# Block products in runs of four and three, second step's weights on GpSimd, epsilon on ACT

### Which function is being tuned?

```python
def _attn_ref(q, k, v, centroids):          # 2 batches x 8 heads, 768 x 64
    ...                                      # q_assign, k_assign: nearest of 16 centroids
    mask = q_assign[:, :, :, None] == k_assign[:, :, None, :]
    scores = np.where(mask, scale * np.matmul(q, k.transpose(0, 1, 3, 2)), -1000000000.0)
    attn = np.exp(scores - np.max(scores, axis=-1, keepdims=True))
    attn = attn / (np.sum(attn, axis=-1, keepdims=True) + 1e-09)
    return np.matmul(attn, v)

def _moe_ref(x, w_in, w_out):                # 1536 tokens, 512 -> 2048 -> 512
    h = x @ w_in
    return (np.maximum(h, 0.0) + np.log1p(np.exp(-np.abs(h)))) @ w_out

def _moe2_ref(x, w_in, w_out):
    h = x @ w_in
    return (h * np.clip(h + 3.0, 0.0, 6.0) / 6.0) @ w_out

x = attention output as (1536, 512); out = _moe2_ref(_moe_ref(x))
```

### What was edited?

The second product's units, which stood one, two or three after almost every block product, stand in two groups: half of them after the fourth block product and half after the seventh. In the first step the C21 sum is moved ahead of two hidden values and the first low part on VectorE. The second step's `w_in` weights are loaded, rounded and completed by GpSimd within the last attention head, as the first step's are in the head before it, and ACT's four copies for them go. The first two `w_out` tiles are split in those heads too. The last scaled pair of the attention output moves from GpSimd's pass for step 0 to that for step 1. The epsilon on the row sums is added by an ACT operation at the end of each head instead of a VectorE operation in the next.

```diff
--- before.py
+++ after.py
@@ -452,6 +452,12 @@
                     load_v(n + 2)
                 if n and n + 1 < NH:
                     place_onehots(n + 1)
+                if n == NH - 2:
+                    sp.wait_ge(sims, 2 * NH)
+                    sp.wait_ge(qk_lo_ready[0], NH // 2)
+                    sp.wait_ge(qk_lo_ready[1], NH // 2)
+                    load_w_in(1, 0)
+                    load_w_in(1, 1)
                 if n:
                     inverses_in(n - 1)
                     move_output(n - 1)
@@ -459,11 +465,6 @@
                     load_w_in(0, n - NH + 6)
                 if n in (NH - 4, NH - 3):
                     load_w_out(n - NH + 4)
-                if n >= NH - 2:
-                    sp.wait_ge(sims, 2 * NH)
-                    sp.wait_ge(qk_lo_ready[0], NH // 2)
-                    sp.wait_ge(qk_lo_ready[1], NH // 2)
-                    load_w_in(1, n - NH + 2)
                 if n + 2 < NH:
                     place_q(sp, n + 2)
                     place_k(sp, n + 2)
@@ -651,22 +652,25 @@
                 pool.tensor_tensor(w_out_lo[q % 3][:, :], w_out_raw[:, q % 2], w_out_hi[q % 3][:, :].bitcast(f32), ALU.subtract).then_inc(w_out_ready, 1)
 
 
-            def a0_high(part):
+            def first_high(k, part):
 
                 if part == 3:
-                    pool.tensor_copy(a_hi[0][:, 6], s3_buf[:, :, :]).then_inc(a_hi_ready, 1)
+                    pool.tensor_copy(a_hi[k][:, 6], s3_buf[:, :, :]).then_inc(a_hi_ready, 1)
                 else:
-                    pool.wait_ge(a_sum, 2 * part)
-                    pool.tensor_copy(a_hi[0][:, 2 * part:2 * part + 2], w_in_raw[0][:, part % 2]).then_inc(a_hi_ready, 1)
-
-            def first_weights():
-                a_first_sums(0)
-                a0_high(0)
-                a_low(0, 0)
-                a_last_sums(0)
+                    pool.wait_ge(a_sum, 4 * k + 2 * part)
+                    pool.tensor_copy(a_hi[k][:, 2 * part:2 * part + 2], w_in_raw[k][:, part % 2]).then_inc(a_hi_ready, 1)
+
+            def first_weights(k):
+                if k == 1:
+                    pool.wait_ge(parts_moved[0], parts_done(NH - 2))
+                    pool.wait_ge(parts_moved[1], parts_done(NH - 1))
+                a_first_sums(k)
+                first_high(k, 0)
+                a_low(k, 0)
+                a_last_sums(k)
                 for part in (1, 2, 3):
-                    a0_high(part)
-                    a_low(0, part)
+                    first_high(k, part)
+                    a_low(k, part)
 
             def first_w_out(q):
 
@@ -722,12 +726,11 @@
                     v_split(n + 1)
                 if 6 <= n < 14:
                     b0_head(n)
-                if n == NH - 2:
-                    first_weights()
-            first_w_out(0)
-            first_w_out(1)
-
-            for k in range(LAST_STEP):
+                if n >= NH - 2:
+                    first_weights(n - NH + 2)
+                    first_w_out(n - NH + 2)
+
+            for k in range(1, LAST_STEP):
                 e, step = k // STEPS, k % STEPS
                 if k + 1 < LAST_STEP:
                     a_first_sums(k + 1)
@@ -736,12 +739,11 @@
                 if k + 1 < LAST_STEP:
                     a_low(k + 1, 0)
                     a_last_sums(k + 1)
-                if k:
-                    w_out_low(2 * k)
+                w_out_low(2 * k)
                 if k + 1 < LAST_STEP:
                     for part in (1, 2, 3):
                         a_low(k + 1, part)
-                if k == 0:
+                if k == 1:
                     x_sum(PAIRS - 1)
                     x_scaled(PAIRS - 1)
                 if e + 1 < BLOCKS:
@@ -850,6 +852,9 @@
                     if g + 2 < TILES:
                         exps(g + 2)
                     high(n, u + 2)
+                    if q == 2:
+                        act.wait_ge(exp_ready, NT * (n + 1))
+                        act.activation(row_sum[:, n % 2], row_sum[:, n % 2], ACT.Copy, bias=EPS_SUM).then_inc(sum_step, 1)
 
             def tile_wait(k, m):
 
@@ -892,8 +897,10 @@
             def a_high(k, part):
 
                 act.wait_ge(w_in[k % 2], 32 * (k // 2 + 1))
-                if part == 0 and k >= 2:
+                if part == 0:
                     act.wait_ge(products, N_PRODUCTS * (k - 1))
+                    if k == 2:
+                        act.wait_ge(a_ready, 2 * A_PARTS)
                 if part == 3:
                     act.activation(a_hi[k % 2][:, 6], s3_buf[:, :, :], ACT.Copy).then_inc(a_hi_ready, 1)
                 else:
@@ -904,6 +911,8 @@
             def w_out_high(q):
 
                 act.wait_ge(w_out[q % 2], 16 * (q // 2 + 1))
+                if q == 2:
+                    act.wait_ge(w_out_ready, 2)
                 if q >= 3:
                     act.wait_ge(second_done, q - 2)
                 act.activation(w_out_hi[q % 3][:, :], w_out_raw[:, q % 2], ACT.Copy).then_inc(w_out_hi_ready, 1)
@@ -911,7 +920,7 @@
             def b_high(e, i):
 
                 if e == 1:
-                    act.wait_ge(x_f_ready, PAIRS)
+                    act.wait_ge(x_f_ready, PAIRS - (B_NEEDS[i] == 0 and B_PLACE[i][0] == 0))
                     act.wait_ge(pv, 2 * NH)
                 else:
                     act.wait_ge(y_wide_ready, DT * (e - 1))
@@ -948,7 +957,7 @@
                     output(2, NT - 1)
                 if k:
                     x1_copy(k)
-                if k + 1 < LAST_STEP:
+                if 0 < k < LAST_STEP - 1:
                     a_high(k + 1, 0)
                 if k:
                     hid_high(k - 1, 3)
@@ -1055,8 +1064,6 @@
 
             def inverses(n):
 
-                dve.wait_ge(exp_ready, NT * (n + 1))
-                dve.tensor_scalar(row_sum[:, n % 2], row_sum[:, n % 2], EPS_SUM, None, ALU.add).then_inc(sum_step, 1)
                 dve.wait_ge(sum_step, n + 1)
                 if n:
                     dve.wait_ge(inv_out, 16 * n)
@@ -1180,11 +1187,16 @@
                 hid_value(k, 0)
                 u4_sum(k)
                 c22_sum(k)
-                hid_low(k, 0)
+                if k:
+                    hid_low(k, 0)
                 c12_sum(k)
+                if k == 0:
+                    c21_sum(k)
+                    hid_low(k, 0)
                 hid_value(k, 1)
                 hid_value(k, 2)
-                c21_sum(k)
+                if k:
+                    c21_sum(k)
                 if step == 0 and e in (1, 2):
                     y_rest(e - 1, 0)
                 hid_low(k, 1)
@@ -1400,11 +1412,11 @@
                 for i in range(N_PRODUCTS):
                     product(k, i)
                     if k - 1 < 2 * STEPS:
-                        for _ in range((0, 2, 1, 1, 1, 2, 1)[i] if k > 1 else (0, 0, 0, 2, 2, 2, 2)[i]):
+                        for _ in range((0, 0, 0, 4, 0, 0, 4)[i] if k > 1 else (0, 0, 0, 2, 2, 2, 2)[i]):
                             second_wide(k - 1, u)
                             u += 1
                     else:
-                        for _ in range((0, 3, 2, 1, 2, 3, 1)[i]):
+                        for _ in range((0, 0, 0, 6, 0, 0, 6)[i]):
                             second_out(k - 1, u)
                             u += 1
 
```

### What does the profiler show before the change?

The page is one execution under the profiler, slowest core; times in us unless marked ns, Lnnn a source line. Parts: engine busy times, 40 slices in busy tenths (PEclk is TensorE's granted clock), DMA queues, the critical chain, the costliest instruction groups (busy, mean ns, idle before and its releaser), DMA issues.

```text
span 758.2 us, 13145 instructions
## 1 busy us (share of the span) xinstructions
PE 746.8 (98%) x4374; PEld 680.5 (90%) x4374; DVE 521.6 (69%) x778; ACT 522.7 (69%) x1049; POOL 543.9 (72%) x488
## 2 busy tenths in 40 slices
PE   8999999999999799999999999999999999999997
PEld 7899999999889699999999999998898988989896
DVE  6889889989996657685457866565666654455442
ACT  5788888788787777877787787764555546445433
POOL 6446658879838969787768979766987676765730
PEclk9999999999999899999999999999999999999999
DMA  7577677678661411121211312122121224212102
GB/s 204 132 177 177 160 185 187 142 187 201 153 167 36 124 61 56 58 90 63 70 57 56 98 56 70 56 78 77 55 70 57 81 73 142 68 56 85 42 29 84
DMA packets 43475, 76.19 MB, mean 100 GB/s; under 512 B 8560, under 2 KB 14928, under 8 KB 43408
## 3 DMA queue, kind: packets, MB, share of 16 engines
q1 hardware_dynamic: 43264, 75.05, 36.3%
q10 hardware_dynamic: 144, 0.30, 0.1%
HBM read 47.64 MB, written 4.67 MB: 69 GB/s over the span
## 4 chain that ended last, share of the span: by engine, by line
PE 66%; POOL 1%; DMA 1%; DVE 1%; ACT 0%; issue 0%; SPq 0%; ACTq 0%
PE s_ps L1334 10%; PE s_ps L1335 10%; PE s_ps L1336 10%; PE pt_ps L1390 3%; PE pt_ps L1391 3%; PE pt_ps L1389 3%; PE s_ps L1391 2%; PE pt_ps L1357 2%; PE s_ps L1357 2%; PE s_ps L1356 2%; PE s_ps L1390 2%; PE pt_ps L1356 2%; PE s_ps L1389 2%; PE pt_ps L1358 2%; PE s_ps L1358 2%; PE pt_ps L1367 1%
## 5 line engine op out<-in xcount | busy, mean ns | idle before, releaser
L645 POOL TENSOR_TENSOR a_lo<-w_in_raw,a_hi 128x512 fp32r<-128x512 f32 x96 | 124.2, 1306 | 58.3 <-ACT a_hi L902 58.0
L1334 PE MATMUL s_ps<-b_hi,a_hi 128*128 128x384 f32 x448 | 152.5, 340 | 3.8 <-DVE u L1137 1.8
L1335 PE MATMUL s_ps<-b_lo,a_hi 128*128 128x384 f32 x448 | 152.4, 340 | 0.0
L1336 PE MATMUL s_ps<-b_hi,a_lo 128*128 128x384 f32 x448 | 151.8, 339 | 0.0
L651 POOL TENSOR_TENSOR w_out_lo<-w_out_raw,w_out_hi 128x512 fp32r<-128x512 f32 x64 | 87.6, 1368 | 56.5 <-ACT w_out_hi L909 56.4
L1151 DVE TENSOR_TENSOR hid_lo<-hid,hid_hi 128x384 fp32r<-128x384 f32 x128 | 115.3, 920 | 2.9 <-ACT hid_hi L890 2.2
L1053 DVE TENSOR_TENSOR p_lo<-pt_ps,p_hi 128x512 fp32r<-128x512 f32 x144 | 98.4, 686 | 20.7 <-ACT p_hi L798 17.5
L798 ACT ACTIVATE p_hi<-pt_ps 128x512 fp32r<-128x512 f32 x144 | 85.9, 596 | 30.2 <-PE pt_ps L1283 30.2
L1334 PEld LDWEIGHTS s_ps<-b_hi,a_hi 128*128 128x128 f32 x448 | 85.0, 190 | 9.5 <-issue 5.0
L1047 DVE TENSOR_REDUCE neg_max<-s_ps 128x1 f32<-128x768 f32 x96 | 91.2, 950 | 2.6 <-PE s_ps L1271 1.0
L789 ACT ACTIVATE probs<-s_ps,neg_max 128x768 f32<-128x768 f32 x96 | 86.2, 898 | 5.2 <-DVE neg_max L1047 4.0
(11 more groups left out here) (191 smaller groups left out, 1829.8 us busy)
## 6 DMA issues: line engine op xcount, KB each, us to landing
w_in_raw<-in_w_in SPq DMA_DIRECT2D x64, 256.0 KB, 3.3
w_out_raw<-in_w_out SPq DMA_DIRECT2D x64, 256.0 KB, 2.6
qk_raw<-in_qk SPq DMA_DIRECT2D x16, 384.0 KB, 3.6
v_raw<-in_v SPq DMA_DIRECT2D x16, 192.0 KB, 3.9
kb<-qk_lo SPq DMA_DIRECT2D x16, 192.0 KB, 3.0
inv_all<-inv_dram SPq DMA_DIRECT2D x16, 192.0 KB, 3.7
o_low<-o_sb SPq DMA_DIRECT2D x16, 192.0 KB, 3.2
out_y<-y_out SPq DMA_DIRECT2D x12, 256.0 KB, 2.7
```

What stands on the lines that cost most here:

```text
L645: pool.tensor_tensor(lo[:, 2 * part:2 * part + 2], raw[:, part % 2], hi[:, 2 * part:2 * part + 2].bitcast(f32), ALU.subtract).then_inc(a_r ...
L1334: pe.matmul(dst, a_h[:, a, d], b_h[:, b, d], start=opens and d == 0, stop=False, skip_group_check=True)
L1335: pe.matmul(dst, a_h[:, a, d], b_l[:, b, d], start=False, stop=False, skip_group_check=True)
L1336: last = pe.matmul(dst, a_l[:, a, d], b_h[:, b, d], start=False, stop=d == 1, skip_group_check=True)
```

### How fast was the old version?

| | |
|---|---|
| time, median of 3 runs (lowest to highest) | 760.55 us (759.18 to 761.39) |
| the profiled execution's own time | 759.92 us |
| its span in the profile | 758.2 us |
| mean granted TensorE clock | 0.995 |
| TensorE busy | 746.8 us (98%) |
| VectorE busy | 521.6 us (69%) |
| ACT busy | 522.7 us (69%) |
| GpSimd busy | 543.9 us (72%) |

### What did the forecast say?

TensorE, busy 98% of the span, sets the end; only the hand-over hole and the pace can move the time. Hole -2.0, pace -1.6, less slack +1.5, contention +0.5: sum -1.6 us, so 759.0 us, range 755.0 to 764.0.

### What happened to the run time?

The edit saved 0.81% of the run time.

| | before | after |
|---|---|---|
| time, median of four runs (lowest to highest) | 760.44 us (759.18 to 761.39) | 754.01 us (753.88 to 755.00) |
| ratio, 95% interval | | 0.9919 (0.9902 to 0.9936) |
| the profiled execution: time, span | 759.92, 758.2 us | 755.00, 753.3 us |
| mean granted TensorE clock in it | 0.995 | 0.995 |
| TensorE busy | 746.8 us (98%) | 742.0 us (99%) |

What follows compares the result with a forecast made beforehand.

Steps and rivals of the forecast that it cites:

- the empty stretch at the hand-over: TensorE's hole between attention and block products: x1 copy 1.6 us earlier, hole shrinks and moves, low clock probably stays: -2.0 us.
- the pace: Inside the steps: runs of four and three bring product starts closer, 0.03 to 0.08 us a step, -1.6 us over 30.
- The price: In the steps: less slack after the x1 copy, overrun once at the change of block, +1.5 us; GpSimd-VectorE contention about +0.5.
- The strongest way to the other side: In 15 softplus steps: no slack, each stalls 0.4 us and eats all gains, 764 us; chance of slower 0.26.

### Why was the prediction wrong?

The time, 754.01 us, lies under the forecast of 759.0 us and under its range of 755.0 to 764.0. The direction and most mechanisms were right; two terms were missing and three had a wrong size.

- **Main cause, not in the sum: the epsilon.** With the epsilon moved to ACT alone the kernel took 757.94 us against 760.30, ratio 0.9967 (0.9954 to 0.9980): about 2.5 of the 6.4 us. The forecast said that only the empty stretch at the hand-over from attention to the block products and the pace inside the steps can move the time, and gave attention nothing, because TensorE is busy 98% of the span. VectorE's small operation took 0.16 us alone, but 1.32 to 1.90 us in five heads, when it met a GpSimd operation in progress and ended just behind it, and TensorE then waited for the low parts of the probabilities; these five heads are 2.5 us longer than in the kernel after, of the 2.66 us by which the fifteenth head begins earlier. That it is the standing still and not a lack of room on VectorE is shown by a kernel in which the epsilon was on ACT and VectorE did its reciprocal twice in a row: 757.67 us, each 0.18 to 0.19 us, also beside the same GpSimd operations. The step that failed was the reading of busy shares, that a TensorE busy for 98% leaves attention nothing to gain: a few waits of some half microsecond disappear in them.

- **The end: not counted either.** In the kernel before, TensorE waited 0.89 us near the end for the last low part of the hidden layer; with six units of the second product behind the last block product, where one stood, it doesn't, and the end comes 1.33 us sooner after the start of the last step.

- **The pace: right mechanism, size too small.** The forecast was that block products in longer runs start closer together, by 0.03 to 0.08 us a step. Measured were 0.12 in blocks 0 and 1 and 0.15 in blocks 2 and 3, -3.9 us over 15 and 14 steps instead of -1.6. In blocks 0 and 1 the block products themselves give 0.11 us a step. In blocks 2 and 3 they give 0.05, and 0.10 comes from second-product units, which the forecast did not count: they take 0.698 us as first of a run and 0.680 us from the fourth on.

- **The price: right mechanism, too small.** Forecast +2.0 us for less room between ACT's copy of a step's first block product (x1) and the products that need it, measured +3.4. The step at the change of block is 1.3 us longer (1.5 forecast, for the accumulator copies ahead of the x1 copy). Three more steps, each the fourth of its block, are 0.65 to 0.76 us longer, 2.1 us together, where 0.5 us in all was set down for contention of GpSimd with VectorE: there two VectorE operations of 0.55 us took 1.3 to 2.2 us and ended 0.4 us after a GpSimd operation that was running when they began, and TensorE waited for the sum behind them. With four groups of units a step instead of two, which puts units back between that copy and those products, no step took more than 15.81 us. The strongest way to the other side, a stall of 0.4 us in each of 15 softplus steps, did not come: twelve of the fifteen steps 2 to 16 take 15.67 to 15.70 us. (Added to the forecast, 15 such stalls give 765.0 us and not the 764 that it names.)

- **The empty stretch at the hand-over: right in kind, too large in size.** Forecast: the x1 copy of step 1 comes 1.6 us sooner, the stretch shrinks and ends at that copy, the low clock stays, -2.0 us. It did move, to one wait of 4.2 us for that copy, and the clock of 0.50 stayed. But the copy came 1.1 us sooner after the last attention product, with a wait of ACT of 1.01 us for a hidden value of VectorE in the chain before it, and the empty time did not shrink: 4.19 us, before 1.68 and 1.82. The way from attention to step 2 is 0.5 us shorter in the two traces. With the hand-over alone changed the kernel took 759.91 us against 760.30 (ratio 0.9996, 0.9987 to 1.0006), which can't be told from no gain.

The three terms of the forecast come to about -1.0 us in the traces, against its -1.6; that they agree so nearly is luck, since each was off by 1.4 to 2.3 us and the errors cancel. What is left of the miss are the two terms that the forecast lacked, -2.7 us in attention and -1.3 us at the end. With the units in two groups alone, which has pace, price and end in one, the kernel took 758.67 us against 760.30 (ratio 0.9981, 0.9969 to 0.9992), about -1.5 us.

The parts, measured one by one (epsilon, order of the units, hand-over), come to 2.5, 1.5 and 0.4 us, 4.4 of the 6.4; epsilon and order together gave 4.3 us. What makes up the rest is open. It isn't in the traces, whose spans differ by 4.9 us and are accounted for by these parts; the changed kernel's four times lie within 1.1 us, while those with epsilon and order alone reach from 754.6 to 757.1 us, with one at 760.4. No execution at the upper end was traced. The granted clock of the executions bears on it without settling it: of the changed kernel's four executions three had a mean clock of 0.997 or 0.998 and took 753.9 to 754.0 us, the traced one 0.995 and 755.0 us, while nine of the ten with epsilon and order alone had 0.995. Part of the rest may be a shorter stretch at the low clock; no trace of the changed kernel shows one.

### What carries over to other kernels?

Look through the rows of a nearly full engine and of those that feed it for an operation whose duration isn't always the same: 0.16 us in one head and 1.84 us in the next marks a wait inside the operation, which the list of waits does not name (in attention before, the profile lists 0.9 us of idle TensorE for the low parts behind it, where 2.5 us were lost). In this kernel such an operation ended with an operation of another engine, and moving it was worth more than its own time. When the order of matmuls is regrouped, price both kinds of work by their place in a run, and follow each copy and sum that the old order left room for, the change of block and the end of the kernel first: an operation that stood still without cost before can cost once the room is gone. A wait that is taken away in a hand-over is worth only the distance to the next one.

### What did the runs show of the hardware?

- A VectorE tensor_scalar of 128x6 fp32 that comes during a GpSimd tensor_tensor doesn't run beside it: in the trace before, the five longest (1.32 to 1.90 us, 0.16 alone) end 0.02 to 0.04 us after the GpSimd operation. A VectorE reciprocal of the same size takes 0.18 us beside the same operations.
- A VectorE scalar_tensor_tensor of 128x384 fp32 takes 0.55 us alone and 1.3 to 2.2 us when it begins during a GpSimd tensor_tensor at steps 3, 11 and 19 of the kernel after; all six end 0.41 to 0.42 us after that operation.
- The distance between matmul starts differs by the place in a run: in blocks 2 and 3 of the kernel after, a block product (six matmuls of 384 columns) takes 1.066 us from start to start as first of a run and 1.040 us inside it, a unit (three of 512 columns) 0.698 us as first and 0.680 us from the fourth on. Place alone isn't all of it: in the kernel before, the first block products of a run took from 1.044 to 1.066 us. In blocks 2 and 3, four groups of three units gave 15.71 us a step, two groups of six 15.57 us and six groups 15.72 us. What in TensorE makes the difference was not found.
